# Five reciprocals taken a chunk sooner, and four negations moved from ACT to DVE

## The diff under test

The reciprocal moves into a function. In slots below 0 DVE takes the one of chunk `ca + 2` (before: `ca + 1`) behind the w chain and the scaling. In slot 0 none is taken, and from slot 1 on the old order holds. In slots below 0 DVE also makes the negated scores of chunk `ca`, by four multiplications with a column of -1 right behind the masked scores; ACT makes them from slot 0 on.

```diff
+    minus = sb("minus", [T, 1])
...
             result(late(here(c, 1)))
-            if real(ca):
+            if real(ca) and c >= 0:
                 act.wait_ge(lkb_out, ca + 1)
                 upto(act, turned, ca // G)
...
+        def invert_w(n):
+            if real(n):
+                dve.wait_ge(winc_out, n + 1)
+                upto(dve, kb_scaled, n - 1)
+                vec.reciprocal(winv[:, n % 2], winc[:, n % WIN]).then_inc(winv_out, 1)
+
+        def negate(n):
+            upto(dve, turned, n // G)
+            dve.wait_ge(lkb_out, n + 1)
+            at0 = n % G * H
+            for i in range(B):
+                rows = b_rows(i)
+                ins = vec.tensor_tensor(lc[rows, :, at0:at0 + H].rearrange("p t (j z) -> p z j t", z=Z), lkt[rows, n % LEAD, :, i // 2 * J:(i // 2 + 1) * J],
+                                        minus[rows].unsqueeze(1).unsqueeze(1).to_broadcast([C, Z, J, C]), ALU.mult)
+            ins.then_inc(lc_out, 1)
...
+        vec.memset(minus[:], -1.0)
...
             split(splits(c - 1, 2))
-            n = ca + 1
-            if real(n):
-                dve.wait_ge(winc_out, n + 1)
-                upto(dve, kb_scaled, n - 1)
-                vec.reciprocal(winv[:, n % 2], winc[:, n % WIN]).then_inc(winv_out, 1)
+            if c > 0:
+                invert_w(ca + 1)
             if real(c):
...
             scale_kb(ca + 1)
             if c < 0:
+                invert_w(ca + 2)
                 turn_halves(halved(c))
             if real(ca):
                 dve.wait_ge(pe_lkb, ca + 1)
...
                 turn_w(ca + 2)
             else:
+                if real(ca):
+                    negate(ca)
                 corners(halved(c))
                 join(halved(c))
```

## The program it belongs to

```python
for t in range(768):
    y[t] = r[t] @ state
    Sa = state @ a[t]
    state = state * w[t][None, :] - outer(Sa, b[t]) + outer(v[t], k[t])
x = y                                             # (3072, 320)
x = (sigmoid(x @ w_gate) * (x @ w_val)) @ w_out   # width 1536
h = x @ w_in                                      # width 2048
out = (h * sigmoid(1.702 * h)) @ w_out2
```

## Baseline

| | |
|---|---|
| time, median of 3 | 1172.04 us (1171.6 to 1174.96) |
| profiled execution: time, span | 1171.51 us, 1169.8 us |
| PE, DVE, ACT, GpSimd busy in the span | 1086.2, 564.2, 437.3, 499.6 us |
| PE busy from 30 to 40, 50 to 60, 240 to 280 us | 2.64, 8.81, 39.09 us |
| granted clock of PE in these (1.00 is full) | 0.50, 0.50, 1.00 |
| DVE's w chain, start to start of the next work | 39.97 to 42.23 us |
| DVE tensor_tensor of 128x256 (line 1044) | 0.383 us |
| GpSimd's inversion of the first pair (lines 199, 201) | 5.1 + 5.5 us busy, 2.2 us idle between |

### Its profile

One profiled execution on the slowest core, in us unless ns is written; L12 is line 12 of the kernel. 1 busy time (PEld: TensorE's weight loads), 2 busy tenths in 40 slices (PEclk: granted clock), 3 DMA queues, 4 the chain that ended last, 5 costly groups with the idle time before them and its releaser, 6 DMA issues.

```text
span 1169.8 us, 40193 instructions
## 1 busy us (share of the span) xinstructions
PE 1086.2 (93%) x17452; PEld 903.5 (77%) x17452; DVE 564.2 (48%) x824; ACT 437.3 (37%) x738; POOL 499.6 (43%) x793
## 2 busy tenths in 40 slices
PE   3568778999999999999999999999999999999998
PEld 2456666777777777777777777777899999999997
DVE  7545567667545464546444423233434344444343
ACT  2433444444444443344432222243333333333332
POOL 3468886848466667674938100163110101010000
PEclk9567779999999999999999999999999999999999
DMA  6344426676766667666744554695201010100000
GB/s 97 59 66 75 75 55 196 199 202 168 196 184 164 163 163 185 164 164 173 201 128 140 141 159 130 223 320 172 77 1 50 1 49 0 49 0 22 0 22 22
DMA packets 207009, 136.19 MB, mean 116 GB/s; under 512 B 166017, under 2 KB 184193, under 8 KB 206849
## 3 DMA queue, kind: packets, MB, share of 16 engines
q1 hardware_dynamic: 194592, 126.33, 40.8%
q10 hardware_dynamic: 12256, 7.51, 2.5%
HBM read 107.61 MB, written 21.23 MB: 110 GB/s over the span
## 4 chain that ended last, share of the span: by engine, by line
PE 82%; DVE 5%; issue 4%; ACT 3%; DMA 3%; SPq 1%; POOL 1%; ACTq 0%; DVEq 0%; POOLq 0%
PE ps L457 6%; PE ps L446 6%; PE ps L1283 5%; PE ps L1282 5%; PE ps L1281 5%; PE ps L459 5%; PE ps L458 5%; PE ps L1301 4%; PE ps L1300 4%; PE ps L1302 4%; PE ps L503 3%; PE ps L505 2%; PE ps L504 2%; PE ps L461 2%; PE ps L460 2%
## 5 line engine op out<-in xcount | busy, mean ns | idle before, releaser
L187 POOL TENSOR_TENSOR ws<-ws,tmp 128x30 f32<-128x30 f32 (+4 forms) x330 | 196.5, 595 | 25.8
L184 POOL TENSOR_TENSOR tmp<-ws 128x30 f32<-128x30 f32 (+4 forms) x330 | 180.8, 548 | 23.8
L1118 POOL CAST x_a<-x_in 128x1536 f32 (+1 forms) x6 | 8.8, 1474 | 320.4 <-PE ps L1304 190.6
L457 PE MATMUL ps<-x_a,gv 128*128 128x512 f32 x288 | 125.8, 437 | 13.4 <-DVE pair L887 7.2
L1363 DVE TENSOR_TENSOR g<-pair,ps 128x512 f32<-128x512 f32 x96 | 66.0, 688 | 134.7 <-ACT pair L1342 134.7
L1283 PE MATMUL ps<-wo_hi,gv 128*128 128x320 f32 x384 | 118.7, 309 | 0.0
L1282 PE MATMUL ps<-wo_lo,gv 128*128 128x320 f32 x384 | 118.5, 309 | 0.0
L1281 PE MATMUL ps<-wo_hi,gv 128*128 128x320 f32 x384 | 118.2, 308 | 0.0
L459 PE MATMUL ps<-x_a,gv 128*128 128x512 f32 x288 | 114.0, 396 | 0.0
L458 PE MATMUL ps<-x_l,gv 128*128 128x512 f32 x288 | 113.7, 395 | 0.0
L1342 ACT ACTIVATE pair<-ps 128x512 f32<-128x512 f32 x96 | 57.5, 599 | 147.5 <-PE ps L1304 147.5
(11 more groups left out here) (144 smaller groups left out, 2302.4 us busy)
## 6 DMA issues: line engine op xcount, KB each, us to landing
gv<-gv_t SPq DMA_DIRECT2D x60, 768.0 KB, 5.6
wo<-wo_t SPq DMA_DIRECT2D x60, 320.0 KB, 3.3
gv_t<-gv SPq DMA_DIRECT2D x12, 768.0 KB, 3.7
winv_kb<-winv SPq DMA_DIRECT2D x120, 40.0 KB
nat_w<-w_dram SPq DMA_DIRECT2D x96, 40.0 KB, 2.3
nat_v<-v_dram SPq DMA_DIRECT2D x192, 20.0 KB, 2.0
nat_r<-r_dram SPq DMA_DIRECT2D x192, 20.0 KB, 3.3
wo_t<-wo SPq DMA_DIRECT2D x12, 320.0 KB, 4.5
```

Source lines behind the costliest of these rows:

```text
L184: engine.tensor_tensor(tmp[:, 0:below, 0:j], ws[:, j + 1:C, j:j + 1].to_broadcast([T, below, j]), ws[:, j:j + 1, 0:j].to_broadcast([T, bel ...
L187: engine.tensor_tensor(ws[:, j + 1:C, 0:j], ws[:, j + 1:C, 0:j], tmp[:, 0:below, 0:j], ALU.add).then_inc(step, 1)
L457: mm(out, hi[:, cols], x_a[:, at0, m], start=m == 0, stop=False)
```

## Expected

A chain through successive chunks, no busy engine, was taken as the bound; 6 us saved in one interval and 1 to 2 in neighbours, limited by GpSimd, left 5.5: 1172.0 less 5.5 gives 1166.5 us, range 1163.0 to 1170.0.

## Timing with the edit

Faster: a run takes 0.54% less time than it did.

| | before | changed | ratio, 95% interval |
|---|---|---|---|
| first measurement | 1174.93 us, median of 10 | 1167.61 us, median of 10 (1165.8 to 1171.54) | 0.9946 [0.993, 0.9961] |
| second measurement | 1173.98 us, median of 29 | 1171.92 us, median of 12 (1168.29 to 1176.8) | 0.9984 [0.9966, 1.0003] |

The change is faster by 6 us in the first measurement (1174.93 times 0.0054). In the second it is 2 us faster, and the interval includes no change. Executions of one and the same kernel lie up to 11 us apart in the second (1167.65 to 1178.57 before), so a gain of this size is read from the traces as well.

The account below looks back on a forecast made before the run.

Parts of the forecast that it names:

- a chain through the chunks: First stretch: one chunk after the other limits, no busy engine; PE's spread waits 23.4 us in five waits for DVE's reciprocal.
- the interval between the masked scores of chunks 1 and 2: DVE, 32.42 to 46.52 us: 14.1 us was to fall to about 8, saving 6.
- its neighbours: Intervals next to that between the masked scores of chunks 1 and 2: each was to save about 1 to 2 us.
- the forecast's sum of DVE's own work: Some 8 us per interval: scores 0.6, negation 1.4, transposition 1.2, w chain 2.3, scaling 0.7, reciprocal 2.1.
- The negations: Four on DVE straight after the scores: 1.4 us, in place of ACT's 2.54 us that began 1.1 us later.
- the way to a slower kernel of about 1174 us: Strided negations cost DVE as much as ACT, w chain pushed behind, PE's clock low longer; slower got chance 0.05.
- GpSimd's inversion: Limit by the scores of chunk 3: about 13 us from the transposition, with about a microsecond of slack before.
- the transposition in front of it: DVE's transposition of the scores, from which GpSimd's inversion runs, was to come 4.4 us earlier.
- chunk 0 of the recurrence 5 to 6 us sooner: Start of the recurrence, after the first stretch: was to come 5 to 6 us sooner, with GpSimd's inversion as limit.
- the shift lasts to the end: Recurrence: each chunk's chain is PE's and ACT's, unchanged, later PE nearly full, so the whole 5.5 us was to remain.

## Afterwards

### Why the prediction was right in direction and in the first measured time, and wrong in some of its steps

**The main cause.** The change is faster because DVE takes the reciprocals of the first chunks in time in which it stood idle, so that PE no longer waits for them in front of each spread: PE's waits for reciprocals before chunk 0 fell from five (23.4 us) to two (14.4 us), of which 11.0 us are the first wait of either kernel. With the reciprocals moved alone they fell just as far, the preparation ran as fast as with the whole change (masked scores of chunk 3 at 53.89 us, with the change 54.21, before 56.60), and the kernel took 1170.41 us against 1171.82 before (ratio 0.9979, interval 0.9963 to 0.9995). With the negations moved alone it took 1176.19 against 1171.82 (1.0035, 1.0014 to 1.0056): slower. The first addition to the recurrent state, where chunk 0 of the recurrence shows, sorts all traces in the same way: 73.5 and 73.7 us without either move, 68.6 to 71.4 in the five with the reciprocals moved, 76.6 with the negations alone. PE's clock does not explain it: its granted mean from 24 to 64 us was 0.54 of full in both kernels.

**The bound and the direction were right.** The prediction said that a chain through the chunks and no busy engine decides there, and it saved 6 us in the interval between the masked scores of chunks 1 and 2 plus 1 to 2 us in its neighbours. The scores of chunk 2 came 6.5 us sooner (40.04 instead of 46.52). The interval itself fell from 14.1 to 9.3 us, where about 8 had been forecast. In it DVE is now the limit, as the forecast's sum of DVE's own work had it: it was busy 9.1 of the 9.3 us, and the 1 us too much is that of the negations.

**The negations were mis-sized.** The prediction put four at 1.4 us, from a DVE operation on 128x256 of 0.383 us, which is the shortest of that line's 24 (their median is 0.424). They took 2.4 us, 0.59 each, hardly less than on ACT (2.54). With only the negations moved, those 2.4 us stood between the scores and the next reciprocal, and PE's waits for reciprocals rose from 23.4 to 27.2 us. The prediction had named negations as dear as ACT's, with the w chain pushed behind them, as the way to a slower kernel of about 1174 us. That price came true and the slower kernel did not, since the reciprocals no longer stood between the negations and PE's spread. What makes one slower than the operation on 128x256 was not isolated; the negation writes every 32nd element of a row. The Trainium skill, "SBUF — State Buffer", in the section on the DMA port swizzle, says that each access that crosses to a new 16-byte line pays a penalty; the 0.59 against 0.42 us goes that way, and no run here separates the stride from the rest.

**The limit was another.** The prediction let GpSimd's inversion stop the gain at the scores of chunk 3, with the transposition in front of it 4.4 us sooner. The transposition came 2.9 us sooner (33.90 instead of 36.77). GpSimd was done at 48.8 us and DVE asked for its result only at 51.33. What stopped the gain was the load of w of chunk 5, issued at 42.58 us behind sixteen loads of v and r in SP's queue: DVE waited 2.98 us for it, and of the 6.5 us at chunk 2 only 2.4 were left at chunk 3. With that load issued ahead of the sixteen, the wait was gone, the scores of chunk 3 came at 52.91 instead of 54.21, and DVE then did wait 0.99 us for GpSimd. So the predicted limit lay one step behind the real one. In that run the first state addition was 5.1 us sooner than before, inside the 5 to 6 us that the prediction had with GpSimd as the limit. The negations on DVE bring nothing: DVE had the scores of chunk 2 at 40.04 us with them and at 39.81 with ACT negating, and in both cases it then waited for that w, 2.98 and 5.44 us.

**The size.** The prediction brought chunk 0 of the recurrence 5 to 6 us sooner and the end 5.5 us. The first state addition came 3.9 us sooner in one trace of the changed kernel and 2.3 in another, so the path was 1.6 to 3.2 us too generous. The times gave 6 us less in one measurement (1167.61 against 1174.93, ratio 0.9946) and 2 us less in another (1171.92 against 1173.98, ratio 0.9984, interval 0.9966 to 1.0003). The first agrees with the forecast of 1166.5 us (1163.0 to 1170.0), the second lies outside it. That the first came so near is in part luck: the path gave less than 5.5 us, and the kernel before took 1174.93 us in that measurement and not the 1172.0 from which the forecast subtracts.

**That the shift lasts to the end was not shown.** In one trace of the change it did: 3.9 us at the first chunk, 4.3 at chunk 8, 4.1 at the last. In the other 2.3 us had become 2.5 at chunk 8, and the last addition was 1.5 us later than before. These leads are against one trace of the kernel before; a second trace of the same program up to there reached chunk 8 3.0 us sooner than the first, so much of any lead at chunk 8 can be the spread of executions. One thing that takes from the lead was seen. At chunks 9 and 10 PE needs the gate and value weights back from DRAM, and SP issues these reloads between its loads of r, v, a, k and b. PE waited for them 0.76 us before, 1.92 and 1.85 with the change, 2.72 and 1.16 with the reciprocals alone, whose lead fell from 4.7 us at chunk 8 to 0.3 at the last. The wait does not simply grow with the lead: with the negations alone the kernel came to chunk 8 2.8 us later than before and waited 3.5 us. And in the second trace of the change a wait no longer than in the first came with a loss of 4 us behind chunk 8, so the reloads alone do not explain that loss. With two reloads issued sooner in the kernel with the reciprocals alone its two waits vanished and 3.2 us reached the last chunk, but the median time was still only 1.9 us below the kernel before (1172.04 against 1173.98, ratio 0.999, interval 0.997 to 1.0009). So the reloads take from the lead in the traces; that they explain the times was not shown.

**Open.** How much of the gain lasts, between 2 and 6 us, and what makes executions of one kernel differ by up to 11 us. The traces narrow the second: from the last state addition to the end all eight took 461.4 to 463.2 us, so they differ in the recurrence or ahead of it, and there the granted clock of the early chunks and the waits for reloads differ between executions. Whether the negations give anything once the load of w comes in time was not run.

### What to carry to other kernels

An operation that a waiting engine needs next belongs in the idle time before the work it waits for, if its input is there; that alone gave the gain seen in the preparation, and shifting small strided work onto the engine on the chain did not add to it. When an engine gets ahead, look at the queue that feeds it: a load that was in time before can become the next wait, and here its place among the issues decided. Where executions spread by more than the gain, a second measurement and a milestone in the traces are worth more than one median, and the milestone needs two traces of the same kernel as well: here two agreed to 0.2 us at the first chunk and differed by 3 us at chunk 8.

### What the runs showed of the hardware

SP's issue queue held up the work in two places, and in the first of them (20 to 50 us in the changed kernel) the DMA engines were only 33 to 46% busy. A load of 40 KB of w took SP 0.45 us to issue in the median of 96 (0.38 to 1.32), and sixteen loads of 20 KB ahead of one w put it 9 us back (issued at 42.58 us instead of 33.30). The Trainium skill, "Trainium Kernel Development and Optimization", in its key constraints, says that issuing DMAs from several engines saves only the sequencer's issue time; the trace agrees that there is such a time, and in this stretch it is what counts.

A wait of PE can cost more than its length. In the kernel before with two reloads issued sooner, PE stood still for 2.56 us at 310 us, where its granted clock had been 1.00 (2.4 GHz), and from 314 to 320 us the clock was 0.50 (1.2 GHz), with PE busy throughout. From one chunk to the next this trace then took 4.1 us more than the other trace of the kernel before, of which the wait itself makes 1.8.
